# Reordered operand stores, a scaled subtraction for low parts, and a later scaling of x, in a fused attention, MoE and MLP kernel

### Which function is being tuned?

```python
def _attn_ref(q, k, v):            # (4, 8, 576, 64) each
    scores = scale * np.matmul(q, k.transpose(0, 1, 3, 2))
    scores = np.where(mask, scores + bias[None], -1000000000.0)   # causal, window 128
    scores = scores - np.max(scores, axis=-1, keepdims=True)
    attn = np.exp(scores)
    attn = attn / (np.sum(attn, axis=-1, keepdims=True) + 1e-09)
    return np.matmul(attn, v)

def _moe_ref(x, w_gate, w1, w2):   # N=2304, D=512, E=8, F=1024
    logits = x @ w_gate
    P = np.exp(logits - logits.max())
    for _ in range(8):
        P /= P.sum(1, keepdims=True) + 1e-09
        P /= P.sum(0, keepdims=True) + 1e-09
        P *= N / E
    for e in range(E):
        out += P[:, e:e + 1] * (np.maximum(x @ w1[e], 0.0) @ w2[e])

def _moe2_ref(x, w_in, w_out):     # 512 -> 2048 -> 512
    h = x @ w_in
    return (h * np.cos(h)) @ w_out
```

### Which lines change?

The low parts of q and k are computed by `scalar_tensor_tensor` with a scale of 1.0 instead of `tensor_tensor`. In VectorE's stage, the scaling of x (`x_out_pair`) comes after the bias of the next scores instead of before it. The stores of operands 4, 5 and 6 of token pair 1 are queued ahead of the slot loads of pair 1, and those of operands 0, 1 and 2 of pair 2 between these loads. GpSimd makes operands 0 to 2 of pair 2 ahead of the maximum over partitions, and 3 to 6 behind it.

```diff
             for i in (P1, P2, P6, P3, P5):
                 load_slot(0, 0, i, built=0)
-            store_operand(1, 3)
+            for q in range(3, 5):
+                store_operand(1, q)
             sp.wait_ge(biased, ALL)
             load_slot(0, 0, P7, built=0)
             load_slot(0, 0, P4, built=0)
-            for i in (P1, P2, P5):
+            for q in range(5, PRODUCTS):
+                store_operand(1, q)
+            for i, q in ((P1, None), (P2, 0), (P6, None), (P3, 1), (P5, None), (P7, 2), (P4, None)):
                 load_slot(1, 1, i, built=1)
-            for q in range(4, PRODUCTS):
-                store_operand(1, q)
-                load_slot(1, 1, BUILD[q - 1], built=1)
-            load_slot(1, 1, P4, built=1)
-            for q in range(PRODUCTS):
+                if q is not None:
+                    store_operand(2, q)
+            for q in range(3, PRODUCTS):
                 store_operand(2, q)
             load_operands(2, 2, built=2)
@@ GpSimd
+            for q in range(3):
+                make_operand(2, q)
             pool.wait_ge(sk_pmax, 1)
             nc.gpsimd.partition_all_reduce(sk_max[:, 1:2], sk_max[:, 0:1], PART, REDUCE_MAX).then_inc(sk_gmax, 1)
-            for q in range(PRODUCTS):
+            for q in range(3, PRODUCTS):
                 make_operand(2, q)
@@ VectorE, stage(n)
-                if g == 3 and m >= 1:
-                    x_out_pair(m - 1)
                 if g == 5 and m >= 0:
                     divide(m)
                 if g == 0 and m + 1 < BLOCKS:
                     split_pair(m + 1)
                 if n + 3 < ALL:
                     add_bias(n + 3)
+                if g == 3 and m >= 1:
+                    x_out_pair(m - 1)
@@ VectorE, split_pair(m)
-                nc.vector.tensor_tensor(q_lo[:, buf, :], q_raw[:, buf, :], q_hi[:, buf, :].bitcast(F32), ALU.subtract)
+                nc.vector.scalar_tensor_tensor(out=q_lo[:, buf, :], in0=q_raw[:, buf, :], scalar=1.0,
+                                               in1=q_hi[:, buf, :].bitcast(F32), op0=ALU.mult, op1=ALU.subtract)
                 dve.wait_ge(k_high, m + 1)
-                nc.vector.tensor_tensor(k_lo[:, buf, :], k_raw[:, buf, :], k_hi[:, buf, :].bitcast(F32),
-                                        ALU.subtract).then_inc(qk_split, 1)
+                nc.vector.scalar_tensor_tensor(out=k_lo[:, buf, :], in0=k_raw[:, buf, :], scalar=1.0,
+                                               in1=k_hi[:, buf, :].bitcast(F32), op0=ALU.mult,
+                                               op1=ALU.subtract).then_inc(qk_split, 1)
```

### Where does the old version spend its time?

One profiled execution on the slowest core, in us unless ns is written; L12 is line 12 of the kernel. 1 busy time (PEld: TensorE's weight loads), 2 busy tenths in 40 slices (PEclk: granted clock), 3 DMA queues, 4 the chain that ended last, 5 costly groups with the idle time before them and its releaser, 6 DMA issues.

```text
span 2060.2 us, 33506 instructions
## 1 busy us (share of the span) xinstructions
PE 2020.4 (98%) x11190; PEld 1810.5 (88%) x11190; DVE 1012.7 (49%) x2055; ACT 701.3 (34%) x1689; POOL 708.2 (34%) x673
## 2 busy tenths in 40 slices
PE   7989899999999999999999999999999999999999
PEld 5768788989989989989989989989989898998998
DVE  7873355444334334334334334334334347766666
ACT  5773212222222222222222222222122254655655
POOL 6582732222313142222303142222313597423210
PEclk9999999999999999999999999999999999999999
DMA  4467655455455365455455464455455579645544
GB/s 131 142 229 269 268 201 210 170 218 222 154 220 218 158 240 197 177 222 215 157 224 213 157 245 188 179 228 210 157 229 207 226 280 332 254 152 213 222 160 158
DMA packets 99149, 425.02 MB, mean 206 GB/s; under 512 B 28432, under 2 KB 28432, under 8 KB 93968
## 3 DMA queue, kind: packets, MB, share of 16 engines
q1 hardware_dynamic: 99088, 424.20, 53.8%
HBM read 386.42 MB, written 37.75 MB: 206 GB/s over the span
## 4 chain that ended last, share of the span: by engine, by line
PE 93%; DVE 3%; issue 2%; DMA 1%; POOL 0%; ACT 0%; SPq 0%; DVEq 0%; ACTq 0%; POOLq 0%
PE bank L660 33%; PE bank L677 31%; PE mix_bank L677 16%; PE mix_bank L660 9%; PE bank L572 1%; PE bank L593 1%; PE mix_bank L610 1%; DVE probs L993 1%; DVE h_lo L1235 0%; DVE k_lo L1062 0%; DMA operands<-staged 0%; PE bank L694 0%; PE bank L623 0%; POOL staged L484 0%; DMA q_raw<-in_qT 0%
## 5 line engine op out<-in xcount | busy, mean ns | idle before, releaser
L660 PE MATMUL bank<-ring,w 128*128 128x384 f32 x3960 | 723.8, 336 | 10.1 <-issue 8.2
L660 PEld LDWEIGHTS bank<-ring,w 128*128 128x128 f32 x3960 | 692.7, 188 | 17.7 <-issue 9.7
L677 PE MATMUL bank<-w,h_hi 128*128 128x512 f32 x1920 | 593.7, 390 | 0.0
L846 ACT ACTIVATE h_turn<-bank 128x384 f32<-128x384 f32 x360 | 176.4, 490 | 1032.5 <-PE bank L660 1031.2
L677 PEld LDWEIGHTS bank<-w,h_hi 128*128 128x128 f32 x1920 | 360.1, 188 | 72.7
L677 PE MATMUL bank<-w,h_lo 128*128 128x512 f32 x960 | 375.2, 391 | 0.0
L677 PE MATMUL mix_bank<-w,h_hi 128*128 128x512 f32 x960 | 297.0, 391 | 2.2 <-DVE h_lo L1235 2.1
L435 POOL CAST w<-raw 128x512 fp32r<-128x512 f32 x80 | 51.9, 649 | 618.1 <-PE bank L660 618.1
L1141 DVE SCALAR_TENSOR_TENSOR h_lo<-bank,h_hi 128x384 fp32r<-128x384 f32 x288 | 159.7, 554 | 155.7 <-ACT h_hi L851 151.2
L1164 DVE SCALAR_TENSOR_TENSOR y<-bank,route,y 128x512 f32 x168 | 120.4, 751 | 197.2 <-PE bank L677 195.7
L660 PE MATMUL mix_bank<-ring,w 128*128 128x384 f32 x1080 | 216.6, 334 | 0.0
(11 more groups left out here) (120 smaller groups left out, 1885.4 us busy)
## 6 DMA issues: line engine op xcount, KB each, us to landing
ring<-operands SPq DMA_DIRECT2D x420, 768.0 KB, 8.0
operands<-staged SPq DMA_DIRECT2D x42, 768.0 KB, 4.2
raw<-in_wA SPq DMA_DIRECT2D x20, 1024.0 KB, 10.4
raw<-in_wB SPq DMA_DIRECT2D x20, 1024.0 KB, 6.4
k_raw<-in_kT SPq DMA_DIRECT2D x16, 288.0 KB, 3.2
q_raw<-in_qT SPq DMA_DIRECT2D x16, 288.0 KB, 3.5
out<-y SPq DMA_DIRECT2D x18, 256.0 KB, 2.4
vv<-in_v SPq DMA_DIRECT2D x32, 128.0 KB, 2.4
```

Source lines behind the costliest of these rows:

```text
L660: last = nc.tensor.matmul(bank[4 * f + PRODUCT_BANK[i]][:, 0:TOK], w1[:, i, w, c, fs], ring[:, i, x, c, :], start=(c == 0 and s == 0 and i ...
L677: last = nc.tensor.matmul(bank[Y_BANK[SUB * j + n]][:, :], h[:, j, f, ns], w2[:, w, f, :], start=(f == order[0] and s == 0), stop=(f == or ...
L846: nc.scalar.activation(h_turn[:, j, f, :], bank[src][:, 0:TOK], ACT.Copy, scale=scale).then_inc(kept, 1)
```

### How fast was the old version?

| what | before |
|---|---|
| time, median of 3 | 2056.93 us (2055.64 to 2058.73) |
| the profiled execution's own time | 2062.02 us |
| its span | 2060.2 us |
| TensorE matmul busy | 2020.4 us (98%), 11190 instructions |
| VectorE busy | 1012.7 us (49%) |
| ScalarE busy | 701.3 us (34%) |
| GpSimd busy | 708.2 us (34%) |
| granted TensorE clock, mean | 0.995 |
| chain that ended last | PE 93%, DVE 3%, issue 2%, DMA 1% |

### What was expected?

The prediction took TensorE to bound the kernel nearly throughout. It took 10.7 us of waiting at the third MoE period, less one microsecond for Sinkhorn work, as about 10 us saved, with little expected in attention: 2047 us, range 2043 to 2051.

### What happened to the run time?

Run time stayed within half a per cent, up by 0.16%.

The changed kernel takes 2060.1 us in the median of 20 runs (2057.77 to 2062.9), the kernel before 2056.9 us (2054.79 to 2061.55, 20 runs). The ratio is 1.0016, with a 95% interval of 1.0009 to 1.0023: slower by about 3.3 us, beyond its interval, where 10 us less were forecast.

The account below looks back on a forecast made before the run.

Parts of the forecast that it names:

- The idle at the third MoE period goes: Start of the third MoE period: TensorE's 7.61 us idle ends as operands come earlier; about 10 us saved.
- The microsecond that it took off for the Sinkhorn work: Third MoE period: one microsecond taken off the gain for Sinkhorn work that the faster period will meet.
- GpSimd's new schedule: Pair 1's last operands near 174 us, three of pair 2 by about 190, maximum 14 us, four more ending near 222.
- 10.7 us as waiting for tiles: Start of the third MoE period: 7.6 + 2.5 + 0.6 us of TensorE time, all read as waiting for operand tiles.
- The scaled subtraction is worth little: Attention, low parts of q and k: little gain expected, since the scaled form also stretches beside GpSimd.
- The bias ahead of x is worth within 1.5 us either way: Attention: bias fills VectorE's 1.65 us wait for denominators, may delay x by 0.1 to 0.2 us in some blocks.
- The strongest way to the other side: Early stores delay second period's tiles, x later in every block loses 3 us, late maximum eats the gain: about 2059 us.

### Why was the prediction wrong?

The main cause: the kernel became slower because the scaling of x was put behind the bias of the next scores. The bias waits for transposes that TensorE has just issued and then takes 0.56 us itself, x waits behind it, and TensorE's product with v, which writes the PSUM bank that x is read from, waits for x: 0.6 to 1.1 us in each of 14 blocks, 13.1 us of waits in all in place of 2.4. With only the scaling of x put back ahead of the bias, the changed kernel took 2047.68 us instead of 2060.1 us; with only the new order of the two put into the kernel before, it took 2072.44 us instead of 2056.17 us. The reordered stores gained nearly what was forecast (8.9 us of 10), and this loss ate it.

Point by point:

- **The idle at the third MoE period goes.** Right. It fell from 7.61 us to nothing. With the stores, loads and GpSimd's order changed alone the kernel took 2047.32 us against 2056.17 us, 8.9 us less; in the profiles the stretch from the start of the second period (index 1) to the second half of the third one's first layer went from 50.6 us (200.39 to 251.00) to 40.0 us (196.50 to 236.52). The forecast for this part was 10 us. The microsecond that it took off for the Sinkhorn work is not seen in the profiles: from the place just named to the same one a period later, both kernels take 33.0 us. Why the medians differ by 8.9 us and this stretch by 10.6 us was not found.
- **GpSimd's new schedule.** Right, and on the safe side. Forecast: the last operand of pair 1 near 174 us, three of pair 2 near 190, 14 us for the maximum, the last of pair 2 near 222. Measured with that part alone: 170.3, 184.5, 14.8 and 216.1 us. The operands were ready 11 us before TensorE came to them (227.45 us). In the fully changed kernel GpSimd and TensorE are both 14 to 15 us later (231.1 and 241.5 us), and about 10 us are left between them.
- **10.7 us as waiting for tiles.** The prediction added 7.6 us idle, 2.5 us for 24 slow matmuls and 0.6 us more. The sum held (10.6 us in the profiles), one term was misread. The first 24 matmuls took 6.93 us instead of 4.4 not for want of tiles alone: the granted clock had fallen. The kernel before, busy time by stretch (us from the span's start, length, busy times, PEclk, DMA):

```profile
228.00:239.00 11.00, 3.50 (x16) 2.57 (x14) 2.05 (x3) 0.00 (x0) 9.70 (x8) 0.77 0.68 248
239.00:242.50 3.50, 3.40 (x11) 3.33 (x12) 0.00 (x0) 0.49 (x1) 0.00 (x0) 0.50 1.02 425
242.50:246.10 3.60, 3.53 (x15) 2.94 (x13) 0.90 (x2) 0.91 (x3) 0.00 (x0) 0.76 1.02 427
246.60:251.00 4.40, 4.38 (x27) 4.40 (x27) 2.84 (x7) 0.93 (x2) 1.85 (x2) 1.00 0.85 324
```

  After 7.6 us without work TensorE ran at 0.50 of its clock, the lower of the two levels, and came back to 1.00 while it worked. Without the idle the changed kernel had no slow stretch (1.00 from 241.5 to 246 us), and with only the order of bias and x changed, where 7.3 us of idle stayed, the 24 matmuls took 6.92 us. So both go together. The Trainium skill, "TensorE: Matmul & The Clock Gate", section "What's actually happening", lists these two levels, 1.2 GHz for an idle array and 2.4 GHz for a busy one; the trace agrees, with 0.50 and 1.00.
- **The scaled subtraction is worth little.** Right. With the stores, loads and GpSimd's order changed and x ahead of the bias, the kernel took 2047.68 us with the scaled form and 2047.32 us with the plain one. Durations of the two forms in these two kernels, first the plain one, then the scaled one, min/median/max in ns:

```profile
L1063 DVE TENSOR_TENSOR q_lo<-q_raw,q_hi x16: 748/752/2281, 5.2 to 138.1; 128x576 fp32r<-128x576 f32 x16
```

```profile
L1063 DVE SCALAR_TENSOR_TENSOR q_lo<-q_raw,q_hi x16: 746/798/2281, 5.2 to 138.4; 128x576 fp32r<-128x576 f32 x16
```

  The least and the largest duration are as good as the same: either form is stretched up to threefold. The Trainium skill, "SBUF — State Buffer", section "Who interferes with whom", says that a VectorE instruction with two SBUF inputs contends with a GpSimd instruction that reads SBUF, and both forms have two. The traces agree: the scaled form of `k_lo` took 0.75 us at 12.13 us, while GpSimd stood idle, and 1.82 us at 21.85 us, beside a GpSimd subtraction that took 1.66 us itself, where the same one on the next tile, at 24.22 us, took 1.28.
- **The bias ahead of x is worth within 1.5 us either way.** This is the step that failed. It was priced at 0.1 to 0.2 us in some blocks; it cost about 1.1 us in a typical block (8.04 to 9.13 us), 12.4 us in all. The prediction read VectorE's 1.65 us wait for the denominators as a hole that the bias would fill, and named no wait of the bias itself. But the bias has one, on the transposes of the group whose score buffer it writes, four groups back. In one block of the changed kernel the bias could not start before 55.37 us when x could at 54.7, and its own 0.56 us came on top of the hole instead of into it. With six score buffers instead of four in the changed kernel, which removes that wait and leaves the order, the kernel took 2050.88 us: 9.2 of the 12.4 us came back. Not all of the 9.2 us need be that wait, as deeper buffers also shortened a block (8.83 us) below what it takes with x first (9.52 us); in two blocks without other waits they gave back 0.4 to 0.5 of the 1.1 us.
- **The strongest way to the other side** named a later x in every block as costing 3 us, together with a gain lost elsewhere, and gave 2059 us. Its time was near by luck, from the wrong sum: the later x cost 12.4 us, because of the bias and not of the stores, and the gain was not lost.

### What carries over to other kernels?

Before an operation is moved ahead of another on an in-order engine to fill its wait, list all waits of the one that is moved, the reuse of its output buffer among them, and compare when each is ready: the hole is filled only if the moved one is ready at its start. And ask who waits for the one that is now second; here a delay of about a microsecond on an engine that was 49% busy reached the engine that was 98% busy in nearly every block. A change of several parts can hold a gain and a loss of about the same size: only runs of single parts showed that 9 us of gain were in this one.

### What did the runs show that was not expected?

- The granted clock dips at different places in the attention, and the waits do not explain where. In the changed kernel TensorE waited 1.40 us until 132.5 us, and the stretch from 130 to 140 us had a granted clock of 0.83:

```profile
130.00:140.00 10.00, 7.93 (x91) 6.46 (x87) 7.24 (x29) 5.83 (x22) 6.98 (x6) 0.83 0.76 247
```

  The kernel before with only the bias put ahead of x has the same wait of 1.40 us there (until 131.48 us), and a full clock:

```profile
130.00:140.00 10.00, 7.19 (x90) 5.54 (x88) 8.22 (x28) 6.81 (x26) 6.47 (x6) 1.00 0.70 234
```

  The changed kernel with x ahead of the bias has a full clock in that stretch too, but a low one in the next:

```profile
130.00:140.00 10.00, 8.68 (x110) 6.67 (x108) 6.25 (x24) 6.92 (x26) 6.74 (x6) 1.00 0.72 262
140.00:150.00 10.00, 7.22 (x64) 6.24 (x64) 7.50 (x27) 5.24 (x20) 9.55 (x7) 0.66 0.70 234
```

  Over 100 to 170 us the clock that was missing adds up to 5.1 us in the changed kernel (three stretches of 10 us at 0.83) and to 3.4 us in each of the other two kernels (two such stretches at 0.83 with only the bias ahead of x, one at 0.66 with x ahead again). By these profiles, then, at most 1.7 us of the changed kernel's loss are such clock (an estimate from these rows). From its first x to the matmuls of the gate it takes 151.0 us, against 149.5 us with only the bias put ahead of x and 138.2 us with x ahead again. Whether its other executions had the same dips is not known.

- The same code can fall differently beside GpSimd from one execution to the next. In the profiled execution of the kernel before, the low parts of the second block took this long (VectorE's timeline):

```profile
12.17 1.83 DVE L1060 TENSOR_TENSOR q_lo<-q_raw,q_hi 128x576 fp32r<-128x576 f32 x1
13.92 1.81 DVE L1062 TENSOR_TENSOR k_lo<-k_raw,k_hi 128x576 fp32r<-128x576 f32 x1
```

  GpSimd was at work beside them:

```profile
12.11 1.27 POOL L417 TENSOR_TENSOR w_sum<-raw 128x512 f32<-128x512 f32 x1 [2.73 <-DMA raw<-in_wA]
13.46 1.66 POOL L419 TENSOR_TENSOR raw<-raw 128x512 f32<-128x512 f32 x1
```

  In the kernel with only the stores, loads and GpSimd's order changed, whose VectorE code is the same, they began at 10.98 us, GpSimd's subtractions only at 12.91 us, and the low parts took 0.75 us each. Its first scaling of x began at 25.96 us instead of 29.80, and that of the fully changed kernel at 27.89. So the profiled execution of the kernel before lost 1.9 us to the changed one ahead of the first x alone, a part of why the first two profiles look equal; the medians of 20 runs do not.
